# Writing out the loop of a fused token-mixing and two-MLP kernel, with a lag of four chunks, other chunks for the side work and every second clamp on ScalarE

## The diff under test

The hardware loop goes, and the same halves are written out for all tiles on every engine. LAG is 4 instead of 3, and the hand-over steps (MID_AT, END_AT) stand one chunk later. The mixing and softmax steps, the block turns (`flip`), the splits of the input (`turn_at`) and the turns of tile 1's products stand at other chunks, and in the lead-in two weight splits move behind the first input splits. In 29 halves of the first MLP the chunks 1, 3, 5 and 7 are clamped on ScalarE: Relu(0.5 - 0.5 h), then Relu(1 - that). The second MLP's sums wait for the transpose of the main sum alone. Where the diff below leaves lines out, they are tests on whether a number is known at build time, and the declaration of a semaphore and of an argument.

```diff
--- before.py
+++ after.py
@@ -28,7 +28,7 @@
 AX = mybir.AxisListType
 
 P = 128
-LAG = 3
+LAG = 4
 WARM = 22
 SOFTMAX_STEPS = 6
...
 
 
-        MID_AT = (3, 4, 5)
-        END_AT = (4, 5, 6)
+        MID_AT = (4, 5, 6)
+        END_AT = (5, 6, 7)
         SOFTMAX, MIXING = range(SOFTMAX_STEPS), range(SOFTMAX_STEPS, ATT_STEPS)
         assert ATT_STEPS == 19
...
@@ -178,9 +178,7 @@
 
         def steps_before(s):
 
-            if isinstance(s, int) and s <= 2:
-                return s * SUM_STEPS
-            return s * ATT_STEPS - 2 * (ATT_STEPS - SUM_STEPS)
+            return s * ATT_STEPS - min(s, 2) * (ATT_STEPS - SUM_STEPS)
 
         def summed_product(s, step):
...
             def __init__(self, kind, tile, h, n0, attention=(), flip=None, flip_at=None, turn=None, turn_at=(),
                          mid=None, end=None, splits=(), new_weights=False, sums=None, mid_sums=FIRST,
-                         turn_products=()):
...
                 self.sums = kind if sums is None else sums
-                self.mid_sums = mid_sums
-
-        def tile_of(c, i):
-
-            return Tile(c // 2 if i is None else i + c // 2, c % 2)
-
-        def body(c, i=None, mixes=True, softens=True):
-
-            n0 = c * (2 * CH) + CH if i is None else i * (4 * CH) + (c * (2 * CH) + CH)
-            ended, now, ahead, mixed_tile, soft = (tile_of(c + d, i) for d in (-1, 0, 1, 2, 3))
-            mix = MIXING if mixes else ()
+                self.mid_sums, self.clamp_on_act = mid_sums, clamp_on_act
+
+        def tile_of(c):
+
+            return Tile(c // 2, c % 2)
+
+        def body(c):
+
+            n0 = c * (2 * CH) + CH
+            ended, now, ahead, mixed, soft = (tile_of(c + d) for d in (-1, 0, 1, 2, 3))
+            mixes, softens = mixed.s < TILES, soft.s < TILES
+
+            def mixing(tile, first, slots):
+                return attend(tile, MIXING[first:first + len(slots)], slots) if tile.s < TILES else []
+
             return [
-                Half(FIRST, ahead, 0, n0, end=ended,
-                     attention=attend(mixed_tile, mix[3:5], (1, 7)[:len(mix[3:5])])),
-                Half(SECOND, now, 0, n0 + HC,
-                     attention=attend(mixed_tile, mix[5:12], tuple(range(7))[:len(mix[5:12])])),
-                Half(FIRST, ahead, 1, n0 + 2 * HC, flip=mixed_tile if mixes else None, flip_at=1,
-                     attention=attend(mixed_tile, mix[12:], (0,)[:len(mix[12:])])
-                     + (attend(soft, SOFTMAX, (2, 3, 5, 6, 6, 7), exp=4) if softens else [])),
-                Half(SECOND, now, 1, n0 + 3 * HC, mid=ahead, turn=mixed_tile if mixes else None, turn_at=(0, 1),
-                     attention=attend(soft, MIXING[:3], (2, 6, 7)) if softens else []),
+                Half(FIRST, ahead, 0, n0, end=ended, clamp_on_act=(1, 3, 5, 7), attention=mixing(mixed, 2, (1, 2, 3))),
+                Half(SECOND, now, 0, n0 + HC, attention=mixing(mixed, 5, (0, 1, 2, 4, 5, 6))),
+                Half(FIRST, ahead, 1, n0 + 2 * HC, clamp_on_act=(1, 3, 5, 7), flip=mixed if mixes else None, flip_at=2,
+                     attention=mixing(mixed, 11, (0, 1))
+                     + (attend(soft, SOFTMAX, (3, 4, 6, 6, 7, 7), exp=5) if softens else [])),
+                Half(SECOND, now, 1, n0 + 3 * HC, mid=ahead, turn=mixed if mixes else None, turn_at=(2, 3),
+                     attention=mixing(soft, 0, (0, 1))),
             ]
 
 
 
         TILE1, TILE2, TILE3 = Tile(0, 1, summed=True), Tile(1, 0), Tile(1, 1)
-        SPLITS_EARLY = ((0, 0), (0, 1), (0, 2), (0, 3))
-        SPLITS_NEXT = ((1, 0), (1, 1))
-        PROLOGUE = [
-            Half(FIRST, Tile(0, 0), 0, 0, sums=SECOND, new_weights=True,
-                 attention=attend(TILE1, range(SOFTMAX_STEPS, SUM_STEPS - 1), (2, 3, 4, 5, 6, 7)),
-                 turn=TILE1, turn_products=tuple(zip((3, 4, 5, 6, 7), range(SOFTMAX_STEPS, SUM_STEPS - 2))),
+        SPLITS_EARLY = ((0, 0), (0, 1))
+        SPLITS_NEXT = ((0, 2), (0, 3), (1, 0), (1, 1))
+        PRODUCTS = range(SOFTMAX_STEPS, SUM_STEPS)
+        HALVES = [
+            Half(FIRST, Tile(0, 0), 0, 0, sums=SECOND, new_weights=True, attention=attend(TILE1, PRODUCTS, range(1, 8)),
+                 turn=TILE1, turn_products=tuple(zip((4, 5, 6, 7), PRODUCTS)),
                  splits=((0, 1, 2), (1, 1, 3), (3, 2, 0), (4, 2, 1), (5, 2, 2), (6, 2, 3), (7, 3, 0))),
             Half(FIRST, Tile(0, 0), 1, HC, sums=SECOND, new_weights=True,
-                 attention=attend(TILE1, (SUM_STEPS - 1,), (0,)) + attend(TILE2, SOFTMAX, (1, 2, 5, 6, 6, 7), exp=3),
-                 turn=TILE1, turn_at=(3, 4), turn_products=((0, SUM_STEPS - 2), (1, SUM_STEPS - 1)),
+                 turn=TILE1, turn_at=(3, 4), turn_products=tuple(zip((0, 1, 2), PRODUCTS[4:])),
                  splits=((0, 3, 1), (1, 3, 2), (2, 3, 3), (4, 4, 0), (5, 4, 1), (6, 4, 2), (7, 4, 3))),
             Half(FIRST, TILE1, 0, 2 * HC, mid=Tile(0, 0), mid_sums=SECOND,
-                 attention=attend(TILE2, MIXING[0:2], (6, 7)),
-                 splits=((0, 5, 0), (1, 5, 1), (2, 5, 2), (6, 5, 3))),
+                 attention=attend(TILE2, SOFTMAX, (0, 1, 3, 3, 4, 5), exp=2),
+                 splits=((0, 5, 0), (1, 5, 1), (3, 5, 2), (7, 5, 3))),
             Half(SECOND, Tile(0, 0), 0, 3 * HC, new_weights=True,
-                 attention=attend(TILE2, MIXING[2:10], range(8)),
+                 attention=attend(TILE2, MIXING[0:8], range(8)),
                  splits=tuple((q, 6 + q // PARTS, q % PARTS) for q in range(2 * PARTS))),
-            Half(FIRST, TILE1, 1, 4 * HC, flip=TILE2, flip_at=3,
-                 attention=attend(TILE2, MIXING[10:], (0, 1, 2)) + attend(TILE3, SOFTMAX, (3, 4, 6, 6, 7, 7), exp=5)),
-            Half(SECOND, Tile(0, 0), 1, 5 * HC, new_weights=True, mid=TILE1, turn=TILE2, turn_at=(1, 2),
-                 attention=attend(TILE3, MIXING[:3], (2, 6, 7))),
-        ] + body(1)
-        EPILOGUE = body(TILES - 4, softens=True) + body(TILES - 3, softens=False) + body(TILES - 2, mixes=False, softens=False) + [
-            Half(SECOND, Tile(TILES // 2 - 1, 1), h, 2 * CH * TILES - CH + h * HC, sums=FIRST,
-                 end=(Tile(TILES // 2 - 1, 0), None)[h]) for h in range(2)
+            Half(FIRST, TILE1, 1, 4 * HC, clamp_on_act=(1, 3, 5, 7), flip=TILE2, flip_at=4,
+                 attention=attend(TILE2, MIXING[8:], (0, 1, 2, 3, 4)) + attend(TILE3, SOFTMAX, (5, 5, 7, 7, 7, 7), exp=6)),
+            Half(SECOND, Tile(0, 0), 1, 5 * HC, new_weights=True, mid=TILE1, turn=TILE2, turn_at=(4, 5),
+                 attention=attend(TILE3, MIXING[:2], (0, 1))),
         ]
-
-        def loop_halves(i):
-
-            return body(2, i) + body(3, i), Half(SECOND, tile_of(1, i), 1, i * (4 * CH) + 5 * HC + 2 * CH)
+        for c in range(1, TILES - 1):
+            HALVES += body(c)
+        HALVES += [Half(SECOND, tile_of(TILES - 1), h, 2 * CH * TILES - CH + h * HC, sums=FIRST,
+                        end=(tile_of(TILES - 2), None)[h]) for h in range(2)]
 
         block = ctx.enter_context(nc.Block())
...
@@ -382,22 +377,14 @@
             load_next(3, 1, 1)
             for piece in range(5, 2 * PIECES):
                 load_piece(piece)
-            move_blocks(2, 0)
-            load_next(4, 0, 2)
-            store(0, 0, 0)
-            move_blocks(3, 1)
-            load_next(5, 1, 2)
-            with sp.Fori(0, ROUNDS) as i:
-                store(i * 2 + 1, 1, i)
-                move_blocks(i * 2 + 4, 0)
-                load_next(i * 2 + 6, 0, i + 3)
-                store(i * 2 + 2, 0, i + 1)
-                move_blocks(i * 2 + 5, 1)
-                load_next(i * 2 + 7, 1, i + 3)
-            for s in range(TILES - 5, TILES - 1):
-                store(s, s % 2, s // 2)
-                if s + 3 < TILES:
-                    move_blocks(s + 3, (s + 3) % 2)
+            for s in range(TILES - 1):
+                if s >= 1:
+                    store(s - 1, (s - 1) % 2, (s - 1) // 2)
+                if s + 2 < TILES:
+                    move_blocks(s + 2, s % 2)
+                if s + 4 < TILES:
+                    load_next(s + 4, s % 2, s // 2 + 2)
+            store(TILES - 2, 0, TILES // 2 - 1)
             sp.wait_ge(result_ready[0], 1)
             store_last(sp, 0)
...
@@ -461,10 +448,10 @@
                 m, n, c = ph.kind, ph.n0 + q, ph.h * HC + q
                 first, final = c == 0, c == CH - 1
                 main, tail = sum_main[ph.sums], sum_tail[ph.sums]
-                if first and m == FIRST and not (isinstance(ph.s, int) and ph.s < 2):
+                if first and m == FIRST and ph.s >= 2:
                     pe.wait_ge(mid_tail_ready, ph.s)
-                if first and m == SECOND and ph.sums == SECOND and not (isinstance(ph.s, int) and ph.s == 0):
-                    pe.wait_ge(flat_ready, ph.s)
+                if first and m == SECOND and ph.sums == SECOND and ph.s >= 1:
+                    pe.wait_ge(flat_main_ready, ph.s)
```

(60 more changed lines are left out.)

## The computation

```python
def _attn_ref(x, weight_gen):
    w = np.exp(weight_gen - np.max(weight_gen, axis=-1, keepdims=True))
    w = w / (np.sum(w, axis=-1, keepdims=True) + 1e-09)
    # x_unf[b, s, k]: token s - 6 + k of batch b, zeros ahead of the first; heads of D // H = 24
    return np.einsum('bshk,bskhg->bshg', w, x_unf).reshape(B, S, D)

def _moe_ref(x, w_in, w_out):      # w_in 192 x 2048, w_out 2048 x 192
    h = x @ w_in
    g = np.where(h >= 1, h, np.where(h <= -1, 0.0, (h + 1) ** 2 / 4))
    return g @ w_out

def _moe2_ref(x, w_in, w_out):     # the same shapes
    h = x @ w_in
    return (h - np.tanh(h)) @ w_out

# output = moe2(moe(attention(x).reshape(8192, 192)))
```

## Baseline

| what | us |
|---|---|
| time before, median of 3 runs (lowest to highest) | 1234.71 (1233.92 to 1234.76) |
| the profiled execution's own time | 1235.65 |
| its span | 1233.8 |
| TensorE busy | 1205.6 (98%) |
| VectorE busy | 1037.1 (84%) |
| ScalarE busy | 800.8 (65%) |

### Its profile

One profiled execution on the slowest core, in us unless ns is written; L12 is line 12 of the kernel. 1 busy time (PEld: TensorE's weight loads), 2 busy tenths in 40 slices (PEclk: granted clock), 3 DMA queues, 4 the chain that ended last, 5 costly groups with the idle time before them and its releaser, 6 DMA issues.

```text
span 1233.8 us, 18013 instructions
## 1 busy us (share of the span) xinstructions
PE 1205.6 (98%) x5266; PEld 979.6 (79%) x5266; DVE 1037.1 (84%) x1713; ACT 800.8 (65%) x1426; POOL 43.4 (4%) x43
## 2 busy tenths in 40 slices
PE   7999999999999999999999999999999999999998
PEld 6877688787887888878887887878888888788887
DVE  6799798897978889788897988979798897977665
ACT  4776566666666666567665666656666666667664
POOL 4332000000000000000000000000000000000000
PEclk8999999999999999999999999999999999999999
DMA  8320101011010101101011010110101010000001
GB/s 226 96 60 6 44 14 49 7 19 38 15 48 10 25 28 17 45 14 49 1 20 42 13 49 6 18 39 13 49 10 24 28 18 9 13 14 5 9 1 26
DMA packets 112425, 37.61 MB, mean 30 GB/s; under 512 B 101338, under 2 KB 107990, under 8 KB 112340
## 3 DMA queue, kind: packets, MB, share of 16 engines
q1 hardware_dynamic: 112196, 36.54, 12.4%
q10 hardware_dynamic: 144, 0.20, 0.0%
HBM read 24.89 MB, written 6.29 MB: 25 GB/s over the span
## 4 chain that ended last, share of the span: by engine, by line
PE 44%; DVE 27%; issue 9%; ACT 9%; SPq 8%; DMA 2%; DVEq 0%; POOL 0%; ACTq 0%; POOLq 0%
PE hidden L455 21%; SPq L358 8%; DVE act_full L825 7%; PE sum_main L485 5%; PE sum_tail L486 5%; PE sum_main L474 4%; DVE act_lo L814 4%; PE sum_main L475 4%; PE sum_tail L483 4%; ACT act_hi L625 3%; DVE mixed L748 3%; DVE product L743 3%; ACT curve L644 2%; DVE curve L822 2%; DVE act_full L842 2%
## 5 line engine op out<-in xcount | busy, mean ns | idle before, releaser
L625 ACT ACTIVATE act_hi<-act_full 128x512 fp32r<-128x512 f32 x512 | 322.7, 631 | 303.1 <-DVE act_full L825 235.1
L814 DVE TENSOR_TENSOR act_lo<-act_full,act_hi 128x512 fp32r<-128x512 f32 x512 | 350.4, 687 | 92.7 <-ACT act_hi L625 86.7
L474 PE MATMUL sum_main<-act_hi,down_hi 128*128 128x512 f32 x512 | 202.1, 395 | 13.7 <-ACT act_hi L625 13.7
L485 PE MATMUL sum_main<-act_lo,down_hi 128*128 128x512 f32 x511 | 204.8, 401 | 2.9 <-DVE act_lo L814 1.2
L825 DVE TENSOR_TENSOR act_full<-hidden,curve 128x512 f32<-128x512 f32 x256 | 174.8, 683 | 35.9 <-ACT curve L637 35.0
L455 PE MATMUL hidden<-in_hi,up_hi 128*128 128x512 f32 x512 | 200.7, 392 | 1.8 <-ACT in_hi L590 1.1
L486 PE MATMUL sum_tail<-act_lo,down_tail 128*128 128x512 f32 x512 | 200.7, 392 | 0.0
L455 PE MATMUL hidden<-in_tail,up_tail_hi 128*128 128x512 f32 x512 | 200.5, 392 | 0.2 <-DVE in_tail L768 0.2
L455 PE MATMUL hidden<-in_hi,up_lo 128*128 128x512 f32 x512 | 200.6, 392 | 0.0
L455 PE MATMUL hidden<-in_lo,up_hi 128*128 128x512 f32 x512 | 200.6, 392 | 0.0
L475 PE MATMUL sum_main<-act_hi,down_lo 128*128 128x512 f32 x512 | 200.2, 391 | 0.0
(11 more groups left out here) (93 smaller groups left out, 1073.2 us busy)
## 6 DMA issues: line engine op xcount, KB each, us to landing
x_win<-in_x SPq DMA_DIRECT2D x14, 960.0 KB
out<-raw_up SPq DMA_DIRECT2D x360, 16.0 KB, 1.4
in_lo<-result SPq DMA_DIRECT2D x224, 16.0 KB, 1.8
raw_down<-in_moe_w_out SPq DMA_DIRECT2D x8, 384.0 KB, 4.4
raw_up<-in_moe_w_in SPq DMA_DIRECT2D x8, 256.0 KB, 3.7
raw_up_tail<-in_moe_w_in SPq DMA_DIRECT2D x16, 128.0 KB, 3.5
logits<-in_weight_gen SPq DMA_DIRECT2D x16, 112.0 KB, 2.0
end_main<-result SPq DMA_DIRECT2D x112, 16.0 KB, 1.8
```

Source lines behind the costliest of these rows:

```text
L474: nc.tensor.matmul(main[:, :], down_hi[m][:, c, :], hi[:, :], start=first, stop=False)
L485: nc.tensor.matmul(main[:, :], down_hi[m][:, c, :], lo[:, :], start=False, stop=final)
L625: nc.scalar.activation(act_hi[q % 4][:, :], act_full[q % 2][:, :], ACT.Copy).then_inc(act_hi_ready, 1)
L814: nc.vector.tensor_tensor(act_lo[q % 4][:, :], act_full[q % 2][:, :], act_hi[q % 4][:, :].bitcast(FP32), ALU.subtract).then_inc(act_lo_rea ...
```

## Expected

The prediction took TensorE to bound the steady part, at 2.27 us per chunk of ten matmuls. From 1234.7 us it took 13 (loop turns), 9 (lag and clamps) and 3 (lead-in): about 1210 us, between 1201 and 1224.

## Measured

New time over old: 1.0112, so slower.

| what | before | after |
|---|---|---|
| time, median of 4 runs, us | 1234.74 (1233.92 to 1236.87) | 1248.86 (1248.55 to 1249.38) |
| ratio after to before | | 1.0112, 95% interval 1.0095 to 1.013 |
| span of the profiled execution | 1233.8 | 1247.3 |

The account below looks back on a forecast made before the run.

Parts of the forecast that it names:

- the price of a clamped chunk: On ScalarE in the first MLP: a clamped chunk costs 2.47 us, alternating with 1.84, mean 2.16 us, under TensorE's 2.27.
- The strongest way to the other side: Clamp, square and maximum, waiting in turn, hold up 29 clamped halves by 1.5 us each: 1253 us; chance of slower 0.07.
- The fourth chunk of lag: In the steady part: gives every activation another 2.27 us; together with 116 clamps leaving VectorE it gains 9 us.
- the small gaps: TensorE's steady-part losses besides the loop turns, behind first-MLP halves where VectorE's clamp, mixing step, low part and maximum take 2.57 us.
- Writing out the loop: At the turns of the steady loop: takes away the turns, about half of the 25 us lost over five passages, -13 us.
- The lead-in: TensorE waited 4.6 us there for a product of tile 1; later turns of the products take back about 3 us.

## Looking back

### Why the prediction was wrong

The forecast was 1210 us, faster by 2%; measured were 1248.86 us, slower by 1.1% (ratio 1.0112, 1.0095 to 1.013).

**The main cause: every second clamp of the first MLP on ScalarE.** With all clamps put back on VectorE and the rest as changed, the kernel took 1211.3 us; so the 116 clamps on ScalarE cost 37.5 us, 0.32 us each, and turn a gain of 23 us into a loss of 14.

**The step that failed was the price of a clamped chunk.** The prediction added up ScalarE's own instructions, 2.47 us in a clamped chunk and 1.84 in the next, and found the mean of 2.16 us under TensorE's 2.27. Measured were 2.55 and 2.51 us a chunk in the two clamped halves of a tile. The activation of the first MLP is a chain through two engines: ScalarE can't write the high part of a chunk before VectorE has taken its maximum, and it stands idle meanwhile. The timeline of the changed kernel, ScalarE and then VectorE (start us, length us; L604 high part, L626 clamp, L628 Square, L615 first Relu; L799 clamp, L790 low part, L819 maximum):

```profile
530.96 0.63 ACT L604 ACTIVATE act_hi<-act_full 128x512 fp32r<-128x512 f32 x1 [0.77 <-DVE act_full L819]
531.50 0.62 ACT L626 ACTIVATE curve<-curve 128x512 f32<-128x512 f32 x1
532.15 0.63 ACT L628 ACTIVATE curve<-curve 128x512 f32<-128x512 f32 x1
532.69 0.58 ACT L615 ACTIVATE curve<-hidden 128x512 f32<-128x512 f32 x1
533.54 0.63 ACT L604 ACTIVATE act_hi<-act_full 128x512 fp32r<-128x512 f32 x1 [0.27 <-DVE act_full L819]
534.08 0.62 ACT L628 ACTIVATE curve<-curve 128x512 f32<-128x512 f32 x1
```

```profile
530.25 0.68 DVE L819 TENSOR_TENSOR act_full<-hidden,curve 128x512 f32<-128x512 f32 x1
530.85 0.95 DVE L724 TENSOR_TENSOR mixed<-mixed,product 128x768 f32<-128x768 f32 x1
531.71 0.68 DVE L790 TENSOR_TENSOR act_lo<-act_full,act_hi 128x512 fp32r<-128x512 f32 x1
532.82 0.69 DVE L819 TENSOR_TENSOR act_full<-hidden,curve 128x512 f32<-128x512 f32 x1 [0.42 <-ACT curve L628]
533.42 0.42 DVE L799 TENSOR_SCALAR curve<-curve 128x512 f32<-128x512 f32 x1
534.20 0.69 DVE L790 TENSOR_TENSOR act_lo<-act_full,act_hi 128x512 fp32r<-128x512 f32 x1 [0.36 <-ACT act_hi L604]
534.81 0.68 DVE L819 TENSOR_TENSOR act_full<-hidden,curve 128x512 f32<-128x512 f32 x1
```

Clamped on ScalarE, the loop runs high part, clamp, Square, maximum: 532.82 - 530.25 = 2.57 us from one maximum to the next, over TensorE's 2.27, with ScalarE idle 0.27 us and VectorE 0.42. Clamped on VectorE (533.42), the clamp runs beside the high part of the chunk before (533.54) and the loop is high part, Square, maximum: 534.81 - 532.82 = 1.99 us. So VectorE's clamp cost the chain nothing where no mixing step stood, and moving it added 0.58 us. Where VectorE has a clamp and a mixing step in one chunk, its own work sets the time, 2.40 us with all clamps on VectorE (the prediction had added it up to 2.57), and there the clamp on ScalarE adds only 0.17.

That loop alone is no loss yet: 2.57 and 1.99 us by turns are 2.28 us a chunk, hardly more than TensorE's 2.27. It becomes one because the chain of a whole tile was already full. With all clamps on VectorE a tile took it 73.07 us on average over five tiles, against 72.5 of TensorE, and with the clamps on ScalarE the two first-MLP halves grew by 1.16 and 1.76 us and the tile took 75.90. The halves of the second MLP, where the prediction counted 1.2 us of ScalarE's work a chunk, gave nothing back: they took 16.20 and 19.21 us for eight chunks each, 2.21 us a chunk, since they carry mixing steps and the high and low parts of the inputs. In the 12 tiles of the steady part the cost is 32.9 us, in the last full tile and the half behind it 4.5, and 0.7 before them.

A part of the 0.58 us may come from the order of the program. ScalarE's clamp stands behind the high part of the chunk before, but needs only its own first Relu; ahead of the high part it could have run while ScalarE waited for the maximum (0.27 us in the rows above). No run has that order.

**The strongest way to the other side had the mechanism.** It took clamp, square and maximum in turn, 1.5 us for each of 29 halves, 1253 us in all. The measured halves grew by (1.16 + 1.76) / 2 = 1.46 us and the time was 1248.9 us. It was right in the size and in the two things that mattered: the instructions wait for each other in turn, and neither the lag nor the second halves give it back. Its chance was the mistake. The kernel before shows the loop of 1.99 us in an unclamped chunk to which the second Relu had to be added:

```profile
531.25 0.68 DVE L842 TENSOR_TENSOR act_full<-hidden,curve 128x512 f32<-128x512 f32 x1
533.24 0.68 DVE L842 TENSOR_TENSOR act_full<-hidden,curve 128x512 f32<-128x512 f32 x1
```

That the rest of the tile had little room for it had to be read from the times between one maximum and the next, through all four halves of a tile.

**The fourth chunk of lag gave nothing in the steady part.** It was to share a gain of 9 us with the lighter VectorE. With the clamps on VectorE the kernel took 1208.0 us with a lag of three and 1211.3 with four and the later hand-over; with the clamps on ScalarE 1241.4 and 1248.9. With a lag of three and the clamps on VectorE the 12 tiles of the steady part lost 2.0 us, so three chunks were enough once the side steps stood better; and where the activation chain is behind all the time, the longer lag did not help either (75.38 us a tile with three, 75.90 with four). Behind the steady part the lag and the hand-over cost time: the changed kernel's TensorE waited 2.5 us near its end for the input of the second MLP, a wait that is not there with a lag of three. Which of the two does it is not shown, since they were moved together.

**The new places of the side steps were undersized.** The prediction gave them no term of their own in the steady part. With the loop written out, a lag of three and the clamps on VectorE, the new places (with the rest of the change) took the kernel from 1228.5 to 1208.0 us. The loss of the 12 tiles in the steady part fell from 19.3 to 2.0 us. The trace shows one thing that they took away and that the prediction did not look at. In the kernel before ScalarE splits a later tile's input in the first two chunks of a second-MLP half, and there it stood waiting for the DMA that brings the blocks (total, times, longest):

```profile
ACT in_hi L590 <- DMA end_main<-result: 22.0, 14, 4.1
```

With the loop alone written out this was 26.0 us; with the split two chunks later and the other new places 0.5 us, and in the changed kernel nothing. The prediction put all the small gaps down to crowded first-MLP halves. Of the 19.3 us that 12 tiles lost with the loop alone written out, 10.3 lie at the start of the half right behind this wait and 8.6 behind the crowded half. What the later split gives without the other new places is not shown.

**Writing out the loop was oversized.** It was to give 13 us and gave about 6.7 (1228.5 us, ratio 0.995, 0.993 to 0.997), since small waits came back in the tiles that have no turn. That a turn costs is seen in the timeline of before, where TensorE's next down waited 2.24 us for `act_hi`, and ScalarE's first instruction behind the branch stood 2.25 us without a releaser:

```profile
524.82 0.60 ACT L635 ACTIVATE curve<-hidden 128x512 f32<-128x512 f32 x1 [2.25 <-issue]
528.26 0.51 PE L474 MATMUL sum_main<-act_hi,down_hi 128*128 128x512 f32 x1 [2.24 <-ACT act_hi L625]
```

The Trainium skill, "Runtime: NRT & Kernel Launch", section "Instruction fetch mechanics", says that a taken branch to a target outside the fetched window has to bring in the target's page before the engine goes on. The idle 2.25 us, with nothing in the profile to wait for, agrees with that; no run here tells the fetch from the rest of a turn.

**The lead-in gave what was forecast, but by luck.** The prediction let the later turns of tile 1's products give back 3 us. The loss of the six prologue halves and the first full tile fell from 22.8 to 20.1 us, 2.7 back. But with all the new places and a lag of three it was still 22.8 us (23.0 with the clamps on VectorE): TensorE's wait of 4.6 us for a product of tile 1 was gone, but the first half still waited for activations (2.0 and 1.1 us, with the clamps on VectorE), and the first full tile lost 5.7 to 6.8 us where it had lost 2.8. Only with the fourth chunk of lag and the later hand-over did it fall to 20.1 (19.4 with the clamps on VectorE). The first prologue half then lost 2.3 us instead of 9.6, against a new wait of 5.2 us for `in_tail`, the input of the second MLP.

The order of the measured steps, each on top of the one before: before 1234.7, loop written out 1228.5, new places 1208.0, lag of four and later hand-over 1211.3, clamps on ScalarE 1248.9 us.

### What to carry to other kernels

When work goes from one engine to another inside a dependent chain, price the time from one result of the chain to the next, instruction by instruction through all engines, and compare that with the pace of the engine to be fed; busy shares of 81 and 69% hid a chain that was full. Sum it over a whole period of the schedule, since crowded stretches elsewhere use up the room. Work that runs beside the chain costs nothing where it is (here the clamp on VectorE), and close to its full length where it is put into the chain (0.58 us of a 0.62 us instruction). A sign to look for: if the activating engine no longer waits for the matmuls, the chain has become the bound; here a fourth chunk of lag then gave nothing.

The Trainium skill, "Perfetto Trace Analysis", section "Identifying the Most-Contended Engine", takes occupancy of the vector and scalar engines as a fair measure of how near they are to their limit. The measurement differs here: between 600 and 900 us VectorE was busy 247.8 and ScalarE 210.1 of 300 us, and the two together still set 75.9 us a tile. The advice of the same page of the Trainium skill, section "Optimization Strategy", to look at the gaps of the engine and find the semaphore that it waits for, is what finds it: in the rows above each engine's gap ends with the other's work.

### What the runs showed that I had not expected

The same move has very different prices: the clamps on ScalarE cost 5.5 us in the old places, with the loop written out, and 33.4 us in the new ones with the same lag of three (1208.0 to 1241.4). ScalarE's own waits for TensorE don't tell the two apart: in four tiles without these clamps they were 6.5 us in the old places and 5.2 in the new. The times between one `act_full` and the next do, summed over the 12 tiles:

| 12 tiles, us | old places | new places |
|---|---|---|
| the two first-MLP halves grow by | 25.2 | 33.4 |
| the second half of the second MLP shrinks by | 18.8 | 2.1 |
| all four halves grow by | 6.5 | 31.3 |

So of the 24.8 us between the two prices in these tiles 16.7 come from the second half of the second MLP and 8.1 from first-MLP halves that grow more in the new places. Most of the first part is a wait for a DMA: at the split of a later tile's input ScalarE waited for the blocks 20.1 us in these 12 tiles without the clamps and 6.5 with them, which fits the first-MLP half ahead of it being 1.3 us longer and the blocks landing earlier by that much. In the new places this wait was gone before the clamps came.
